# Attention, expert routing and FFN on one core: early rounds with other load order, other buffers and shorter VectorE sequences

## What was changed

Expert 0's first weights come in three parts instead of two (first quarter at once, the rest after the gather). For expert 1 the store of the keys and the load of `rank_row` move from ScalarE's queue to SyncE's, ahead of the second half of w1 and of w2, and w2 waits for `rank_row`. Columns 3 to 6 of round 1 are written into `early_beats`, the buffers of round 0's pieces. The short VectorE sequences of a round are regrouped. TensorE issues fewer matmuls on zeros, transposes expert 0's tokens before the first counts of round 1, and counts round 2 by a table of its own. Left out below are the new semaphore, a memset of `want`'s last column on GpSimd and its count in `CONSTS`.

```diff
@@ -373,6 +374,19 @@
         def ties_of(c):
             return early_ties[:, c, :] if c < EARLY else ties[:, c % 3, :]
+
+        SPARE_COLUMNS = range(3, 3 + EARLY_PIECES // THIRDS)
+
+        def column(r, c):
+
+            if r == 1 and c in SPARE_COLUMNS:
+                at = THIRDS * (c - SPARE_COLUMNS[0])
+                return early_beats[:, at:at + THIRDS, :].rearrange("p a n -> p (a n)")
+            return beats[:, c % 3, :]
+
+        def column_ties(r, c):
+
+            return early_ties[:, c, :] if r == 1 and c in SPARE_COLUMNS else ties[:, c % 3, :]
         PARTS = (range(0, 8), range(8, NT))
         NS_OUT = GT
@@ -559,11 +573,22 @@
                     sp.wait_ge(m_done, NM * (r - 1) + EC)
                 elif r >= 2:
                     sp.wait_ge(m_done, NM * (r - 2) + EC)
+                start = 0
+                if r == 0:
+                    start = FE // 4
+                    sp.dma_start(w1[0][:, :, 0:start], w1_d[bass.ds(n, 1), :, 0:start].rearrange("o (c p) f -> p (o c) f", p=P))\
+                      .then_inc(w1_first, 16)
                 for half in range(2):
-                    if half:
+                    if r == 1 and half:
+                        sp.wait_ge(keys_copied, 1)
+                        sp.dma_start(key_dram[:, :], key_t[:, :]).then_inc(keys_stored, 16)
+                        sp.wait_ge(keys_stored, 16)
+                        sp.dma_start(rank_row[:, :].rearrange("p (t n) -> p t n", n=P),
+                                     key_dram[:, :].unsqueeze(0).to_broadcast([P, NT, P])).then_inc(row_loaded, 16)
+                    if half or r == 0:
                         for k in range(TURNS):
                             sp.wait_ge(gathered[e][k], 16 * (r // 2 + 1))
-                    cols = slice(half * FE // 2, (half + 1) * FE // 2)
+                    cols = slice(half * FE // 2 or start, (half + 1) * FE // 2)
                     sp.dma_start(w1[e][:, :, cols], w1_d[bass.ds(n, 1), :, cols].rearrange("o (c p) f -> p (o c) f", p=P))\
                       .then_inc(w1_loaded[e][half], 16)
                 if r == SPLIT[1]:
@@ -575,6 +600,8 @@
                     return
                 if r >= 2:
                     sp.wait_ge(m_done, NM * (r - 1))
+                if r == 1:
+                    sp.wait_ge(row_loaded, 16)
                 sp.dma_start(w2[e][:, :, :], w2_d[bass.ds(n, 1), :, :].rearrange("o (c p) n -> p (o c) n", p=P))\
                   .then_inc(w2_loaded[e], 16)
@@ -884,8 +912,9 @@
                 act.wait_ge(keys_turned, r - 1)
                 nc.scalar.copy(key_t[:, :], M_BANK[0][0:NT, 0:P] if r in KEYS_BESIDE_FFN else KEYS).then_inc(keys_copied, 1)
-                act.wait_ge(keys_copied, r - 1)
-                act.dma_start(key_dram[:, :], key_t[:, :]).then_inc(keys_stored, 16)
+                if r > 2:
+                    act.wait_ge(keys_copied, r - 1)
+                    act.dma_start(key_dram[:, :], key_t[:, :]).then_inc(keys_stored, 16)
             def load_row(r):
                 act.wait_ge(keys_stored, 16 * (r - 1))
@@ -1008,10 +1037,8 @@
                     nc.scalar.copy(y_hi[:, m, e * CAP:(e + 1) * CAP], M_BANK[m % 2][:, 0:CAP]).then_inc(y_hi_done, 1)
                     if r in (2, 4) and m == 2:
                         copy_x(r + 1)
-                    if r == 0 and m == 2:
+                    if r == 0 and m == 1:
                         store_keys(2)
-                if r == 0:
-                    load_row(2)
             def ffn(j):
@@ -1191,6 +1218,16 @@
             def per_expert(t):
                 return t[:, :].unsqueeze(1).to_broadcast([P, NT, E])
+            def first_wanted():
+
+                chain.after(nc.vector.tensor_reduce(out=best[:, :], in_=logit[:, :, :], axis=AX, op=ALU.max))
+                nc.vector.tensor_tensor(out=key[:, :], in0=best[:, :], in1=cap_val[:, :], op=ALU.min).then_inc(key_ready, 1)
+                chain.after(nc.vector.tensor_tensor(out=eq[:, :, :], in0=logit[:, :, :], in1=per_tile(best), op=ALU.is_equal))
+                chain.after(nc.vector.tensor_tensor(out=eq[:, :, :], in0=eq[:, :, :], in1=expert_no[:, :, :], op=ALU.mult))
+                chain.after(nc.vector.tensor_reduce(out=pick[:, :], in_=eq[:, :, :], axis=AX, op=ALU.max))
+                nc.vector.tensor_tensor(out=want[:, :, 0:E], in0=eq[:, :, :], in1=per_tile(pick), op=ALU.is_equal)\
+                  .then_inc(want_ready, 1)
+
             def wanted_key(r):
                 chain.after(nc.vector.tensor_tensor(out=lm[:, :, :], in0=logit[:, :, :], in1=per_expert(full_pen), op=ALU.add))
@@ -1212,16 +1249,19 @@
                 def piece(lo, hi, op):
-                    return nc.vector.tensor_scalar(out=beats[:, c % 3, lo:hi], in0=rank_row[:, lo:hi],
+                    return nc.vector.tensor_scalar(out=column(r, c)[:, lo:hi], in0=rank_row[:, lo:hi],
                                                    scalar1=key[:, c:c + 1], scalar2=None, op0=op)
                 if c == 0 and r >= 2:
                     dve.wait_ge(row_loaded, 16 * (r - 1))
                 if first == 0:
-                    dve.wait_ge(counted, NT * r + c - 2)
+                    if r != 1 or c < 3 or c in (SPARE_COLUMNS[-1] + 4, SPARE_COLUMNS[-1] + 5):
+                        dve.wait_ge(counted, NT * r + c - 2)
+                    elif c > SPARE_COLUMNS[-1]:
+                        dve.wait_ge(counted, NT * r + c % 3 + 1)
                     if c:
                         piece(0, c * P, ALU.is_lt)
-                    nc.vector.scalar_tensor_tensor(out=ties[:, c % 3, :], in0=rank_row[:, c * P:(c + 1) * P],
+                    nc.vector.scalar_tensor_tensor(out=column_ties(r, c), in0=rank_row[:, c * P:(c + 1) * P],
                                                    scalar=key[:, c:c + 1], in1=tri_after[:, :],
                                                    op0=ALU.is_equal, op1=ALU.mult)
                 last = piece(max(c * P, first * 512), end * 512, ALU.is_le)
@@ -1245,23 +1285,28 @@
                 dve.wait_ge(want_ready, r + 1)
-                chain.after(nc.vector.tensor_tensor(out=lack[:, :, :], in0=COUNT, in1=want[:, :, 0:E], op=ALU.mult))
-                chain.after(nc.vector.tensor_reduce(out=off[:, :], in_=lack[:, :, :], axis=AX, op=ALU.add))
-                chain.after(nc.vector.scalar_tensor_tensor(out=fills[:, :], in0=off[:, :], scalar=1.0, in1=BEHIND,
+                chain.after(nc.vector.scalar_tensor_tensor(out=lack[:, :, :], in0=COUNT, scalar=1.0, in1=want[:, :, 0:E],
                                                            op0=ALU.is_equal, op1=ALU.mult))
-                nc.vector.tensor_reduce(out=part_max[:, :], in_=fills[:, :], axis=AX, op=ALU.min).then_inc(part_ready, 1)
+                nc.vector.tensor_tensor_reduce(out=eq[:, :, :], in0=BEHIND.unsqueeze(2).to_broadcast([P, NT, E]), in1=lack[:, :, :],
+                                               scale=-1.0, scalar=0.0, op0=ALU.mult, op1=ALU.max,
+                                               accum_out=part_max[:, :]).then_inc(part_ready, 1)
             def first_filler(r):
                 dve.wait_ge(across_done, r + 1)
-                chain.after(nc.vector.tensor_reduce(out=top[:, :], in_=ACROSS, axis=AX, op=ALU.min))
+                chain.after(nc.vector.tensor_reduce(out=top[:, :], in_=ACROSS, axis=AX, op=ALU.max, negate=True))
             def assign(r):
-                chain.after(nc.vector.scalar_tensor_tensor(
+                taken = nc.vector.scalar_tensor_tensor(
                     out=got[:, :, :], in0=BEHIND.unsqueeze(2).to_broadcast([P, NT, E + 1]), scalar=top[:, 0:1], in1=want[:, :, :],
-                    op0=ALU.is_le, op1=ALU.mult))
-                nc.vector.tensor_tensor(out=assigned[:, :, :], in0=assigned[:, :, :], in1=got[:, :, 0:E], op=ALU.add)\
-                  .then_inc(round_done, 1)
+                    op0=ALU.is_le, op1=ALU.mult)
+                if r == 0:
+                    taken.then_inc(round_done, 1)
+                    dve.wait_ge(round_done, 1)
+                else:
+                    chain.after(taken)
+                    nc.vector.tensor_tensor(out=assigned[:, :, :], in0=assigned[:, :, :], in1=got[:, :, 0:E], op=ALU.add)\
+                      .then_inc(round_done, 1)
                 chain.after(nc.vector.tensor_tensor(out=free[:, :], in0=free[:, :], in1=got[:, :, E], op=ALU.subtract))
                 chain.after(nc.vector.tensor_scalar(out=cap_val[:, :], in0=free[:, :], scalar1=2 * BIG, scalar2=-BIG,
                                                     op0=ALU.mult, op1=ALU.add))
@@ -1277,6 +1322,11 @@
             def fill_expert(r):
+                fill_slots(r)
+                fill_rest(r)
+
+            def fill_slots(r):
+
                 e = r % 2
@@ -1284,21 +1334,26 @@
                 chain.after(nc.vector.scalar_tensor_tensor(out=full_new[:, e, :], in0=LOADS, scalar=float(CAP),
```

(80 more changed lines are left out.)

## The program it belongs to

```python
def _attn_ref(q, k, v, n_sink, window):            # 2 x 8 heads, 768 positions, 64 wide
    scores = q @ k.T / sqrt(64)                    # kept: 4 sinks, and the last 128 positions
    return softmax(where(keep, scores, -1e9)) @ v

def _moe_ref(x, w_gate, w1, w2):                   # x: 1536 x 512, E = 8 experts, F = 1024
    cap = N // E                                   # 192 tokens for each expert
    logits = x @ w_gate
    order = np.argsort(-logits.flatten())
    for idx in order:                              # greedy: the best pair of token and expert first
        tok, e = idx // E, idx % E
        if assigned[tok] >= 0 or counts[e] >= cap:
            continue
        assigned[tok] = e
        counts[e] += 1
    for e in range(E):
        mask = assigned == e
        out[mask] = np.maximum(x[mask] @ w1[e], 0.0) @ w2[e]

def _moe2_ref(x, w_in, w_out, alpha):              # 512 -> 2048 -> 512
    h = x @ w_in
    return (np.maximum(h, 0.0) + alpha * np.minimum(h, 0.0)) @ w_out
```

## Baseline

| what | value |
|---|---|
| median of 3 executions | 618.41 us (618.11 to 621.4) |
| the profiled execution | 619.76 us, span in the trace 618.0 us |
| mean granted TensorE clock | 0.987 |
| TensorE busy | 602.3 us, 97% of the span |
| VectorE, ScalarE, GpSimd busy | 432.1, 320.8, 216.9 us |
| chain that ended last | TensorE 88%, DMA 4%, VectorE 3%, ScalarE 3% |

### Profiler output for the unedited kernel

The page is one execution under the profiler, slowest core; times in us unless marked ns, Lnnn a source line. Parts: engine busy times, 40 slices in busy tenths (PEclk is TensorE's granted clock), DMA queues, the critical chain, the costliest instruction groups (busy, mean ns, idle before and its releaser), DMA issues.

```text
span 618.0 us, 12839 instructions
## 1 busy us (share of the span) xinstructions
PE 602.3 (97%) x4866; PEld 547.9 (89%) x4866; DVE 432.1 (70%) x1184; ACT 320.8 (52%) x751; POOL 216.9 (35%) x210
## 2 busy tenths in 40 slices
PE   7999999999899999999999999999999999999996
PEld 4789997589799898899998988999988989999995
DVE  5788999797396879644868796448687657545552
ACT  5889886321125655422256655222566774446663
POOL 5799860210022343130123431201265861123231
PEclk9799999799999999999999999999999999999999
DMA  6788855572700360056003600460026104400001
GB/s 225 242 309 285 283 152 177 181 279 65 277 20 1 120 230 2 2 175 226 2 1 120 231 1 2 179 222 2 1 68 223 34 34 154 137 1 2 0 1 51
DMA packets 32420, 72.89 MB, mean 118 GB/s; under 512 B 2916, under 2 KB 5032, under 8 KB 32360
## 3 DMA queue, kind: packets, MB, share of 16 engines
q1 hardware_dynamic: 28432, 61.22, 28.9%
q0 software_dynamic: 1984, 6.29, 3.0%
q10 hardware_dynamic: 1944, 4.56, 2.1%
HBM read 65.74 MB, written 6.33 MB: 117 GB/s over the span
## 4 chain that ended last, share of the span: by engine, by line
PE 88%; DMA 4%; DVE 3%; ACT 3%; issue 1%; POOLq 0%; POOL 0%; SPq 0%; ACTq 0%; DVEq 0%
PE bank L1993 22%; PE bank L2008 22%; PE bank L1848 11%; PE bank L1839 10%; PE bank L1727 3%; PE bank L1627 3%; PE bank L1589 3%; PE bank L1569 3%; DMA k_raw<-k_t 2%; PE bank L1881 2%; PE bank L1868 2%; PE bank L1651 1%; DMA rank_row<-key_row 1%; ACT prob L828 1%; PE bank L1796 1%; PE bank L1817 1%
## 5 line engine op out<-in xcount | busy, mean ns | idle before, releaser
L735 POOL TENSOR_TENSOR wi_lo<-w_in,wi_hi 128x512 fp32r<-128x512 f32 x64 | 91.6, 1433 | 249.7 <-ACT wi_hi L933 249.5
L1215 DVE TENSOR_SCALAR beats<-rank_row,key 128x512 bf16<-128x512 f32 (+11 forms) x144 | 90.8, 656 | 11.5 <-PE bank L1729 11.5
L2008 PE MATMUL bank<-wo_lo,g_hi 128*128 128x512 f32 x192 | 75.9, 395 | 0.0
L2008 PE MATMUL bank<-wo_hi,g_hi 128*128 128x512 f32 x192 | 75.8, 395 | 0.0
L2008 PE MATMUL bank<-wo_hi,g_lo 128*128 128x512 f32 x192 | 75.7, 394 | 0.0
L1520 DVE SCALAR_TENSOR_TENSOR g<-bank,g_neg 128x384 f32<-128x384 f32 x64 | 35.5, 554 | 46.4 <-ACT g_neg L1023 46.4
L1510 DVE TENSOR_TENSOR g_lo<-g,g_hi 128x384 fp32r<-128x384 f32 x64 | 48.6, 759 | 19.8 <-ACT g_hi L1028 19.6
L1021 ACT ACTIVATE g_neg<-bank 128x384 f32<-128x384 f32 x64 | 31.3, 490 | 55.5 <-PE bank L1993 54.3
L1993 PE MATMUL bank<-y_hi,wi_hi 128*128 128x384 f32 x256 | 56.8, 343 | 0.0
L1993 PE MATMUL bank<-y_lo,wi_hi 128*128 128x384 f32 x256 | 55.2, 337 | 0.0
L1993 PE MATMUL bank<-y_hi,wi_lo 128*128 128x384 f32 x256 | 54.7, 335 | 0.0
(11 more groups left out here) (222 smaller groups left out, 1367.6 us busy)
## 6 DMA issues: line engine op xcount, KB each, us to landing
w_b<-moe_w SPq DMA_DIRECT2D x10, 1024.0 KB, 5.3
w_a<-moe_w SPq DMA_DIRECT2D x8, 1024.0 KB, 5.1
w_a<-moe_w SPq DMA_DIRECT2D x4, 2048.0 KB, 10.4
w_b<-moe_w SPq DMA_DIRECT2D x3, 2048.0 KB, 11.7
k_raw<-k_t SPq DMA_DIRECT2D x11, 512.0 KB, 5.8
q_raw<-q_t SPq DMA_DIRECT2D x11, 512.0 KB, 4.9
w_in<-moe_w_in SPq DMA_DIRECT2D x8, 512.0 KB, 5.2
w_out<-moe_w_out SPq DMA_DIRECT2D x8, 512.0 KB, 5.5
```

The lines of the kernel that those rows point to most:

```text
L735: nc.gpsimd.tensor_tensor(out=wi_lo[:, f % 2, :, :], in0=w_in[:, :, f * P:(f + 1) * P], in1=wi_hi[:, f % 2, :, :].bitcast(F32), op=ALU.sub ...
L1215: return nc.vector.tensor_scalar(out=beats[:, c % 3, lo:hi], in0=rank_row[:, lo:hi], scalar1=key[:, c:c + 1], scalar2=None, op0=op)
L2008: last = nc.tensor.matmul(DOWN_BANK[t][:, :], a[:, f % 3, t * P:(t + 1) * P], w[:, f % 2, :], start=(f == 0 and n == 0), stop=(f == FC - 1 ...
```

## On the chip

New time over old: 1.0055, so slower.

| | kernel before | changed kernel |
|---|---|---|
| median of 20 executions | 618.71 us (616.37 to 621.4) | 622.0 us (619.4 to 624.7) |
| ratio, 95% interval | 1 | 1.0055 (1.0042 to 1.0068) |
| profiled execution, its span | 619.76 us, 618.0 us | 623.67 us, 621.9 us |
| mean granted TensorE clock | 0.987 | 0.987 |
| TensorE, VectorE, ScalarE, GpSimd busy | 602.3, 432.1, 320.8, 216.9 us | 601.7, 433.6, 320.8, 215.9 us |

The busy times hardly moved; the chain did: VectorE's share rose from 3% to 7%.

The account below looks back on a forecast made before the run. TensorE was taken as the limit: waiting on small VectorE operations until its first expert product, then running nearly without a gap. Savings of 1.3 + 0.9 + 1.4 - 0.4 = 3.2 us gave 615.2 us, range 612.9 to 618.6.

Parts of the forecast that it names:

- after that it runs nearly without a gap, so that only work taken off TensorE, or a wait of its own, still counts: From expert 0's first product at 132.52 us on: only less TensorE work or fewer TensorE waits would save time.
- First stretch: Up to expert 0's first product, where TensorE waits on a serial chain of small VectorE operations: 1.3 us saved.
- The shorter filler search and the loads without the sum: Before the first product: two of four small operations dropped, about 0.3 us; loads not waiting for `assigned`, about 0.25 us.
- the way from there to the product, with the rows transposed before the counts: Before the first product: gathered rows transposed earlier, less weight traffic beside the gather, 0.7 us gained, 0.4 us charged for columns.
- hardly faster than TensorE asks for them: Second round's columns, after the earlier transposition: VectorE would barely keep ahead of TensorE, costing 0.4 us.
- Fewer matmuls on zeros ahead of expert 1: Second stretch: the four filler matmuls before expert 1 go, saving 0.9 us of their 1.03.
- The wait of 1.41 us for the row of keys: Second stretch: row stored earlier, loaded before w2, its counts one product later, so TensorE's wait vanishes, 1.4 us saved.
- Waiting for w2: Second expert: w2 issued about 3 us later, needed about 4 us earlier; 0.4 us of waiting allowed.
- The low clock as the way to the other side: When products begin: seven fewer fillers could leave the clock low; with longer w2 wait, 620 us; no chance of its own.

## Review

### Why the prediction was wrong

The forecast was 615.2 us, 3.2 us faster; the kernel took 622.0 us, 3.3 us slower than the 618.71 us before. What the change removes was found and even sized too small. What failed is the step "after that it runs nearly without a gap, so that only work taken off TensorE, or a wait of its own, still counts" as it was used: new waits of TensorE behind its first product were looked for at w2 (the second weights of the second expert) alone, and what the reordering of VectorE's work might cost there was put at nothing, without a reason. The next round's `key` had 0.24 us to spare in the FFN, and the columns of comparisons in the second expert had less than the 2.8 us (1.75 and 1.01) for which VectorE now stands idle ahead of them.

**The main cause: VectorE's work, put into another order, reaches TensorE too late in two places, which cost 3 to 4 us and 2 to 3 us.**

- *Reordered small VectorE operations in the FFNs.* The change computes `full` and `full_pen` (which experts are full, and the penalty for them) behind the slots in every round, not only in the first, and `full_pen` now hangs on `full`. That moves the next round's `key` 0.25 us later. In the kernel before `key` started 0.25 us ahead of GpSimd's subtraction of `wi_lo`; now in the first and second FFN it starts 0.21 us behind and beside it and lasts 1.08 and 1.28 us instead of 0.17, and TensorE waits 1.03 and 1.02 us; in the third its weight loads wait 0.9 us for `wo_lo`. With the old order put back for rounds 2 and later the kernel took 616.37 us, 0.9988 of the kernel before instead of 1.0055, 4.1 us less; with the other half mended already, the same edit gave 0.48%, 3.0 us. Two needless operations of 0.38 us together in the kernel before made it 0.7% slower (1.0070, 1.0045 to 1.0095) with the same two waits, which shows the mechanism by itself.
- *Comparisons behind remainders of y in the second expert.* VectorE, which now makes the remainders of y (`y_lo`, y less its rounded part) earlier in its order, waited 1.75 and 1.01 us for TensorE's products before it began columns 8 and 10, TensorE then waited 0.39, 0.41 and 0.84 us for columns, and in the profiled execution the granted clock went to its low level from 185 to 189 us, another 1.7 us. With two comparisons moved ahead of those remainders (column 8 ahead of the second, 10 ahead of the third), the kernel took 618.02 us, 1.0002 of the kernel before, 3.3 us less than changed; with the other half mended already, the same edit gave 0.34%, 2.1 us. How much of it is the low clock in a usual execution is open: with the old order of the fill alone, the same three waits passed at the full clock.

With both edits it took 614.97 us, 0.9954 of the kernel before (the kernel before had a median of 617.56 us beside these runs). That these 2.8 us are near the 3.2 forecast is in part luck: they come from the stretch ahead of the first product, and behind it the trace is as long as before (485.55 us).

Point by point:

- *First stretch, 1.3 us:* the first product started 2.75 us earlier in the profiles. 0.26 us of that was there already when VectorE wrote the attention's last piece of `logit` (at 103.22 before, now at 102.96), so the change gave 2.5 us. The first choice of experts lost an operation, 0.29 us, but at the last count of round 0 the lead was back at 0.25 us. The shorter filler search and the loads without the sum gave 0.63 us, near the 0.55 forecast; the picks of tokens 0.85; the way from there to the product, with the rows transposed before the counts, 1.02, where 0.3 net had been forecast. The term was too small: I took the second round's columns to arrive "hardly faster than TensorE asks for them", and charged 0.4 us, but expert 0 up to expert 1 took 28.08 us, shorter by just the 0.88 us of the matmuls on zeros, so nothing was lost there.
- *Fewer matmuls on zeros ahead of expert 1, 0.9 us:* 0.88 us, right.
- *The wait of 1.41 us for the row of keys:* gone, right. The store went out at 152.66 and the row was there at 159.97, with the first count at 164.82.
- *Waiting for w2, 0.4 us:* 0.30 us in the changed kernel, none with either edit alone, 0.90 us in the kernel with both edits, where TensorE is earlier. The load took 10.6 us instead of 12.9. Left out was the second half of w1, which the change also puts behind the row of keys: TensorE's weight loads stood idle for 0.40 us for it in the changed kernel.
- *The low clock as the way to the other side:* it was placed at the first products, at seven filler matmuls fewer. Nothing of the kind shows there: the mean granted clock was 0.69 from 110 to 120 us and 0.97 from 120 to 130 us, against 0.70 and 0.96 before. It came 55 us later, behind waits that I had not seen.
- *What was left out:* the turns (7, 8, 10), the columns before which VectorE makes a remainder of y, stand in the diff, and so does `full_pen` computed from `full`. I read neither against the rows of VectorE and GpSimd beside them.

One part is not explained. In the changed kernel and in the four made from it VectorE pauses for 0.26 us behind the small operation that writes `cap_val` in the first FFN, so that its `wo_lo` subtraction starts 0.2 us behind GpSimd's instead of together with it, and TensorE waits 0.85 to 0.87 us for it. (From the start of the first FFN to its transpose of the keys the kernel before took 13.11 us; with the old order of the fill it is still 14.23 us, and this is most of the 1.1 us between them.) The instructions there are the same in both kernels; what makes the pause was not tried. Neither edit removes it.

### What to carry to other kernels

A change of order among small operations that pays in the round where their chain is the limit can cost in later rounds that share the code: look at what the other engines do beside them there, and read the margin (here 0.24 us from the end of `key` to TensorE's reaching for it) before you call it slack. The profile of before often shows the risk: here a 128x8 operation already took 1.17 us beside GpSimd's subtraction. Where one engine serves two consumers in turn, put the work whose input is already there ahead of the work that must still wait; moving two comparisons gave 3.3 us, or 2.1 us where the fill order had been put back already.

### What the runs showed of the hardware

- A VectorE operation on 12 elements with both inputs in SBUF lasted 0.17 us alone and 1.08 to 1.28 us when GpSimd was in a subtraction of two SBUF tensors; it ended 0.03 us after GpSimd did. A reduction with one input (`best`, from 202.36 to 202.61) ran through the start of GpSimd's subtraction at 202.44 in its usual 0.25 us, and did not lengthen GpSimd's 1.26 us either. Of two that overlap, one keeps the other out: where VectorE's `wo_lo` and GpSimd's `wi_lo` both began at 195.34 in the kernel before, VectorE's took 0.68 us, as alone, and GpSimd's 1.82 instead of 1.29; where GpSimd's began at 194.66 and VectorE's at 194.87 in the changed kernel, GpSimd's took 1.43 and VectorE's 1.77 us. The Trainium skill, page "SBUF — State Buffer", section "Who interferes with whom", says that "A DVE instruction with two SBUF inputs contends with a GpSimd instruction that reads SBUF", that the shared port pair is an exclusive lock for which the order of issue decides who blocks, and that on this chip a reduction never contends. By that rule, the trace agrees in all three points.
- So a delay of 0.25 to 0.4 us cost TensorE more than a microsecond where it carried `key` across GpSimd's start: with 0.38 us of extra work on VectorE the stretch from the start of the FFN to its transpose of the keys took 14.29 instead of 13.11 us, in each of two FFNs.
- The granted clock fell from 2.4 to 1.2 GHz behind two microseconds in which TensorE was busy for 0.59 and 0.16 us. In the profile of the changed kernel with the old order of the fill the same three waits (0.39, 0.41, 0.84 us) passed without a fall.
